# ScalarE's weight conversions moved to later places in the step of a split-float32 Strassen MoE kernel

### Which function is being tuned?

```python
def _attn_ref(q, k, v, g_norm):
    kv = np.einsum('bhsd,bhse->bhde', k, v)
    out = np.einsum('bhsd,bhde->bhse', q, kv)
    rms = np.sqrt(np.mean(out * out, axis=-1, keepdims=True) + 1e-06)
    return (out / rms * g_norm).astype(np.float32)

def _moe_ref(x, w_in, w_out, alpha):          # w_in 512x2048, w_out 2048x512
    h = x @ w_in
    g = np.maximum(h, 0.0) + alpha * np.minimum(h, 0.0)
    return (g @ w_out).astype(np.float32)

def _moe2_ref(x, w_gate, w1, w2):             # x 2304x512, w1 8x512x1024, w2 8x1024x512
    logits = x @ w_gate
    P = np.exp(logits - logits.max())
    for _ in range(8):
        P /= P.sum(1, keepdims=True) + 1e-09
        P /= P.sum(0, keepdims=True) + 1e-09
        P *= N / E
    for e in range(E):
        out += P[:, e:e + 1] * (np.maximum(x @ w1[e], 0.0) @ w2[e])

x = _attn_ref(q, k, v, g_norm)                # q, k, v 4x8x576x64; then (b s) x (h d)
result = _moe2_ref(_moe_ref(x, w_in, w_out, alpha), w_gate, w1, w2)
```

### What does the change do?

All of it is in ScalarE's program. In the step of unit u, the conversion of the next unit's plain weight blocks (`first_high(u + 1)`) stood first, ahead of the copy of M1, and now stands behind the high part of block C11 and the first activation factor. The conversion of the difference blocks (`sums_high(u + 1)`) stood behind the copy of M1, and now stands behind the copy of M6 (and, in MLP units, the high parts of C21 and C22). The conversion of the unit's second weights (`second_high(u)`) stood behind C11, and now stands behind the copy of M5. Three waits go: those of `step(1)` on `t_lo` and `w2_lo`, and that of `first_high` on the end of the unit before. Operations, their sizes and the programs of the other engines stay.

```diff
             def first_high(u):
 
-                if u >= 2:
-                    sc.wait_ge(m_done, PRODUCTS * (u - 1))
                 sc.wait_ge(raw1_in[u % 2], 32 * (u // 2 + 1))
...
             def step(u):
                 s = stage_of(u) + 1
                 splits = SPLITS_AT.get(before_last(u), ())
-                if u == 1:
-                    sc.wait_ge(t_lo, 2)
-                    sc.wait_ge(w2_lo, 1)
-                if 1 <= u < UNITS - 1:
-                    first_high(u + 1)
                 sc.wait_ge(m_done, PRODUCTS * u + M1 + 1)
                 nc.scalar.activation(m1s[:, :], chain_bank(u), ACT.Copy).then_inc(snap, 1)
-                if 1 <= u < UNITS - 1:
-                    sums_high(u + 1)
...
                 take_x2(u, 0)
                 side_high(u, C11)
                 take_x2(u, 1)
-                if u >= 1:
-                    second_high(u)
                 if len(splits) > 0:
                     factor_high(s, splits[0])
+                if 1 <= u < UNITS - 1:
+                    first_high(u + 1)
                 sc.wait_ge(m_done, PRODUCTS * u + M6 + 1)
                 nc.scalar.activation(u2s[:, :], chain_bank(u), ACT.Copy).then_inc(snap, 1)
                 take_x2(u, 2)
                 if u >= 1 and mlp(u - 1):
                     rest_high(u - 1, C21)
                     rest_high(u - 1, C22)
+                if 1 <= u < UNITS - 1:
+                    sums_high(u + 1)
                 if len(splits) > 1:
                     factor_high(s, splits[1])
                 sc.wait_ge(m_done, PRODUCTS * u + M5 + 1)
                 nc.scalar.activation(m5s[:, :], side_bank(u), ACT.Copy).then_inc(snap, 1)
                 take_x2(u, 3)
+                if u >= 1:
+                    second_high(u)
                 take_x2(u, 4)
```

### Where does the old version spend its time?

One profiled execution on the slowest core, in us unless ns is written; L12 is line 12 of the kernel. 1 busy time (PEld: TensorE's weight loads), 2 busy tenths in 40 slices (PEclk: granted clock), 3 DMA queues, 4 the chain that ended last, 5 costly groups with the idle time before them and its releaser, 6 DMA issues.

```text
span 2029.8 us, 25867 instructions
## 1 busy us (share of the span) xinstructions
PE 1989.9 (98%) x10204; PEld 1785.2 (88%) x10204; DVE 898.6 (44%) x1390; ACT 823.4 (41%) x1414; POOL 1204.4 (59%) x858
## 2 busy tenths in 40 slices
PE   7899999999999999999999999999999999999999
PEld 6788888888888888988898889888988898888988
DVE  4767667677266223334533332334552333223332
ACT  5744444444433333433443334433443334333432
POOL 2366666576555665566656655666676556655662
PEclk9999999999999999999999999999999999999999
DMA  8512122122122222112232222222213212222221
GB/s 230 124 55 71 52 66 70 42 76 71 42 62 63 63 74 72 63 63 73 73 94 63 70 76 63 63 68 78 63 63 97 81 63 63 64 82 63 63 63 42
DMA packets 174984, 146.42 MB, mean 72 GB/s; under 512 B 9728, under 2 KB 141840, under 8 KB 174864
## 3 DMA queue, kind: packets, MB, share of 16 engines
q1 hardware_dynamic: 174144, 144.74, 24.1%
q10 hardware_dynamic: 720, 0.03, 0.0%
HBM read 140.01 MB, written 4.72 MB: 71 GB/s over the span
## 4 chain that ended last, share of the span: by engine, by line
PE 94%; DVE 4%; ACT 1%; issue 0%; DMA 0%; ACTq 0%; DVEq 0%
PE ps L970 16%; PE ps L969 16%; PE ps L968 16%; PE ps L947 14%; PE ps L945 14%; PE ps L948 14%; PE ps L869 1%; PE ps L984 1%; PE ps L879 1%; DVE hh L696 0%; PE ps L976 0%; DMA wg<-in_moe_w_gate 0%; DVE ssq L638 0%; PE ps L861 0%; PE ps L889 0%
## 5 line engine op out<-in xcount | busy, mean ns | idle before, releaser
L427 POOL TENSOR_TENSOR w1l<-raw,w1h 128x768 fp32r<-128x768 f32 x120 | 222.7, 1856 | 642.2 <-ACT w1h L520 642.2
L970 PE MATMUL ps<-w2h,hh 128*128 128x512 f32 x1440 | 572.2, 397 | 0.0
L945 PE MATMUL ps<-ring_parts,w1h 128*128 128x384 f32 x1680 | 565.7, 337 | 6.2 <-DVE hh L695 4.2
L969 PE MATMUL ps<-w2l,hh 128*128 128x512 f32 x1440 | 569.1, 395 | 0.0
L968 PE MATMUL ps<-w2h,hh 128*128 128x512 f32 x1440 | 563.3, 391 | 1.2 <-DVE hh L695 1.1
L948 PE MATMUL ps<-ring_parts,w1l 128*128 128x384 f32 x1680 | 563.6, 335 | 0.0
L541 ACT ACTIVATE hh<-ps 128x384 fp32r<-128x384 f32 x240 | 118.1, 492 | 585.8 <-DVE ps L707 506.4
L945 PEld LDWEIGHTS ps<-ring_parts,w1h 128*128 128x128 f32 x1680 | 317.2, 189 | 37.2 <-issue 4.8
L431 POOL TENSOR_TENSOR w1l<-tt,w1h 128x1024 fp32r<-128x1024 f32 x120 | 290.3, 2420 | 60.6 <-ACT w1h L526 60.6
L947 PE MATMUL ps<-x_parts,w1h 128*128 128x384 f32 x960 | 324.1, 338 | 0.0
L970 PEld LDWEIGHTS ps<-w2h,hh 128*128 128x128 f32 x1440 | 270.1, 188 | 57.5
(11 more groups left out here) (97 smaller groups left out, 1960.1 us busy)
## 6 DMA issues: line engine op xcount, KB each, us to landing
raw<-in_moe_w SPq DMA_DIRECT2D x384, 256.0 KB, 3.5
raw<-in_moe_w_in SPq DMA_DIRECT2D x48, 256.0 KB, 4.0
raw<-in_moe_w_out SPq DMA_DIRECT2D x48, 256.0 KB, 3.0
qkv<-in_q SPq DMA_DIRECT2D x16, 288.0 KB, 6.4
qkv<-in_k SPq DMA_DIRECT2D x16, 288.0 KB, 6.4
qkv<-in_v SPq DMA_DIRECT2D x16, 288.0 KB, 7.8
out<-acc SPq DMA_DIRECT2D x12, 192.0 KB, 2.5
out<-acc SPq DMA_DIRECT2D x12, 128.0 KB, 2.4
```

The source lines that it names most:

```text
L427: nc.gpsimd.tensor_tensor(w1l[:, u % 2, B22:T1, :].rearrange("p m c -> p (m c)"), r[:, KW:4 * KW], w1h[:, u % 2, B22:T1, :].rearrange("p m ...
L945: nc.tensor.matmul(bank, wh, xh, start=i in (M1, M2, M5) and kt == 0, stop=False, skip_group_check=True)
L969: nc.tensor.matmul(ps[:, t, :], hi, wl, start=False, stop=False)
L970: last = nc.tensor.matmul(ps[:, t, :], lo, wh, start=False, stop=closes_sum(u) and i == 1)
```

### How long did it take before?

| quantity | value |
|---|---|
| median of the runs | 2029.71 us |
| the profiled execution's own time | 2031.65 us |
| span of the profile | 2029.8 us |
| PE busy | 1989.9 us (98%) |
| DVE busy | 898.6 us (44%) |
| ACT busy | 823.4 us (41%) |
| POOL busy | 1204.4 us (59%) |
| share of the chain that ended last | PE 94%, DVE 4%, ACT 1% |

### Faster or slower?

The kernel now needs 1.8% more time.

The kernel after takes 2066.31 us (median of 4 runs, 2063.72 to 2068.68), the kernel before 2029.49 us beside it. The ratio is 1.0182 (95% interval 1.0163 to 1.0202): the change costs about 37 us. The forecast was a gain of 7 us.

What follows compares the result with a forecast made beforehand. TensorE was taken as the bound (98% of the span in steady units). Gate gains of 3.3 + 2.0 + 1.5 + 1.5 + 0.8 = 9.1 us, less 1 to 2 us, left about 7: 2022.5 us, range 2019.5 to 2030.0.

Steps and rivals of the forecast that it cites:

- moved work is free as long as it stays ahead of its deadlines: Steady units: work moved on ScalarE and GpSimd costs nothing while ahead of its deadlines, TensorE being 98% of the span.
- Its one figure for the shift, 4 us: GpSimd's low parts start about 4 us later in the unit; the weights' low parts still keep some microseconds of slack.
- The delayed work falls on VectorE's activation factors, 1 to 2 us in all: Units ahead of a new stage: delayed GpSimd work may hold back the sum M4 waits for, costing 1 to 2 us.
- at worst 1.5 us in each of ten units: Slower case: two-factor units shut VectorE out twice, TensorE waits 1.5 us in each, half the gate's gain: 2040 us.
- up to 9.1 us of waits and slow clock go: Gate's rounds: TensorE's waits for VectorE's low parts and the clock drops behind two long waits could go, 9.1 us.
- The six scalings: Gate's rounds, VectorE: six scalings took 6.2 us with GpSimd at work, ahead of TensorE's 2.0 us wait.
- the wait of 3.3 us: Gate's rounds: TensorE's longest wait for VectorE's low parts, behind a small operation of 2.13 us; it could go.
- The removed waits are covered by others: ScalarE's waits that the change removes are covered by other waits, so removing them frees nothing.

### Why was the prediction wrong, and where it was right?

The forecast was 2022.5 us, a gain of 7 us; the change cost 37 us. The main cause of the 37 us: in 19 of the 24 MLP units, the moved conversions let two of GpSimd's weight subtractions, one behind the other, run at the same time as VectorE's low parts of the hidden blocks C21 and C22 (two of the four blocks of the first matrix product; the pair), which read two operands from SBUF, and the two engines shut each other out. VectorE's pair took 4.19 us in a unit where it had taken 2.37 us, TensorE waited 1.0 to 1.6 us for it in each of the 19 (28.5 us, and 38 us with the waits that followed), and the MLP stage became 42.3 us longer. Three runs show it. With GpSimd held until the pair was made, and ScalarE's order as changed, the kernel took 2015.3 us instead of 2066.3. With GpSimd held until it fell on the pair, and ScalarE's order as before, it took 2102.5 instead of 2030.6. With the plain blocks' conversion alone put back in the MLP's units it took 2014.9.

The Trainium skill's page "SBUF — State Buffer", section "Who interferes with whom", says that a VectorE instruction with two SBUF inputs contends with a GpSimd instruction that reads SBUF, and that the ports that the two share are an exclusive lock. The trace agrees: the pair with both operands in SBUF ended 0.4 us behind the end of GpSimd's operation, while block sums with an operand in PSUM kept 0.55 us with GpSimd at work. With VectorE first, GpSimd was the one held (2.51 us in place of 1.85).

Point by point:

- *No operation of the change ends one of TensorE's waits in the steady units, so moved work is free as long as it stays ahead of its deadlines.* This is the step that failed. The deadlines were kept, and in the experts' units behind the gate the claim held: 15.64 us a unit in both kernels. But an operation has a cost on another engine besides its own deadline. The forecast used just this mechanism for the gate and did not ask which of VectorE's operations stood at the new place in an MLP unit. Its one figure for the shift, 4 us, also holds only for the experts' units (3.5 to 3.9 us); in an MLP unit with a factor to prepare the two subtractions came 6.5 and 5.6 us later, onto the pair. The profile before had the answer: the row L695, `hh<-c,hh`, 48 times at a mean of 1276 ns, beside 558 ns for the same operation on PSUM. It was already shut out in part, and weight loads of TensorE waited for it 21 times (7.9 us).
- *The delayed work falls on VectorE's activation factors, 1 to 2 us in all; at worst 1.5 us in each of ten units.* The factors (the inputs of the Strassen products of the next stage, which VectorE prepares behind the pair) were the wrong victim. TensorE's waits behind them exist (8.3 us over 10), but nine of ten follow a pair that was already late. With GpSimd held until the pair was made, 0.6 us of them were left, although one factor's low part was still stretched to 2.3 to 2.5 us in each of nine units. And 19 units were affected, all in the MLP, not ten: nine of them, where VectorE had two more operations behind the pair, by 3.2 us each, the others by 1.2 or 1.8 us.
- *In the gate's rounds the first microseconds of a unit become free of GpSimd, and up to 9.1 us of waits and slow clock go.* This was right for TensorE's waits. The gate's units won 7.3 us after the change, and some 8.5 us in each of the three other runs that had the new order there, in which the clock stayed at 1.00. In the kernel after one drop to 0.66 took back an estimated 1.7 us (5 us at 0.66). The six scalings fell from 6.2 to 2.5 us, and the wait of 3.3 us went. VectorE itself was held hardly less (24.6 us for three small operations of the rounds in place of 22.7, and the six scalings free); the held operations moved to the middle of the unit, where TensorE waits less for them (0.64 and 0.87 us in one unit). With the new order kept only behind the MLP, the kernel took 2023.1 us against 2030.6. That this lies close to the forecast of 2022.5 us is in part luck: the 1 to 2 us that it allowed for the factors were not lost, and a drop of the clock in unit 25, which the forecast did not have, cost 3.6 us.
- *The removed waits are covered by others.* Nothing speaks against it: the experts' units, which lost such a wait, did not move. It wasn't tried alone.

Of the 42.3 us, 36 are longer waits of TensorE's matmuls (38.2 less the 1.8 of before). TensorE was busy 6.0 us longer (398.3 in place of 392.3 us), of which an estimated 3.6 are the first matmul behind each of the 37 waits (0.50 us in place of 0.39, or 0.41 to 0.45 in place of 0.34); the rest is open.

### What carries over to other kernels?

A GpSimd operation that reads SBUF has two schedules to keep: its deadline, and the absence, while it runs, of VectorE operations that it shuts out: those with two tensors in SBUF, and scalings of one tensor from SBUF to SBUF. Before moving one, list VectorE's operations at the new place by where their operands lie, and compare the mean of the same operation on PSUM and on SBUF operands: a gap there is contention that is already being paid. One small move can win in one stage and lose several times that in another, so price it stage by stage, with the kind of unit that each stage has.

### What did the runs show of the hardware?

- Which of VectorE's operations are held, by their times under GpSimd's low parts and elsewhere: the subtraction of two tensors in SBUF (0.55 us free, 1.5 to 2.8 us held), scalings of one tensor in SBUF (128x18 0.18 to 0.26 us free, 1.4 to 2.1 held; 128x512 0.48 free, 2.1 to 2.6 held). Not held were operations with their source or one of two sources in PSUM (0.56 us in either case), row sums (0.30 us) and reciprocals (0.27 us) in SBUF.
- VectorE got one operation in at each boundary between GpSimd operations. With GpSimd's two back to back, the first low part went in at the boundary and lengthened GpSimd's second operation to 2.67 us from 2.40, and VectorE's second one then waited for all of it. So each short VectorE operation of such a chain cost about the length of one GpSimd operation (4.53 us for two, then 3.13 us for the next).
- The clock falls behind some waits and not behind others. Behind the 19 waits of 1.0 to 1.6 us in the kernel after it stayed at 1.00. Behind the 15 waits of 2.17 us in the run with GpSimd held until it fell on the pair, it fell to 0.50 for some 3.4 us eight times and stayed at 1.00 seven times. Behind the one wait of 1.16 us at the start of unit 25, between small transposes, the next 10 us were granted 1.00 in three kernels (before, the one before with GpSimd held, and the one with the plain blocks put back) and 0.83, 0.66 and 0.66 in the other three. The wait was the same in all six, and the clock's answer cost up to 3.6 us; what decides it stays open.
